# The second expert stage's weight pieces: a packed plan word, a rate of 64/24 per tile, and a lead of one

**Trace summary.** The page is one execution under the profiler, slowest core; times in us unless marked ns, Lnnn a source line. Parts: engine busy times, 40 slices in busy tenths (PEclk is TensorE's granted clock), DMA queues, the critical chain, the costliest instruction groups (busy, mean ns, idle before and its releaser), DMA issues. The chain is left out here.

```text
span 1133.5 us, 30597 instructions
## 1 busy us (share of the span) xinstructions
PE 1079.3 (95%) x7823; PEld 870.5 (77%) x7824; DVE 858.6 (76%) x2059; ACT 285.6 (25%) x549; POOL 379.0 (33%) x535
## 2 busy tenths in 40 slices
PE   5988998999999999999999999989989999999997
PEld 4777775888888888888888888864767888788875
DVE  2778686898989889988898889877675336666862
ACT  3566311222222222222222222221011212112121
POOL 2004442443443434433343343423033223232321
PEclk9799799999999999999999999999999999999999
DMA  8899925777777777777677766752477447777962
GB/s 319 314 377 369 329 101 188 205 215 192 200 196 203 205 201 199 202 198 187 191 203 194 208 197 177 194 142 33 151 241 221 144 147 220 242 229 255 299 211 90
DMA packets 117144, 237.73 MB, mean 210 GB/s; under 512 B 19683, under 2 KB 60819, under 8 KB 116986
## 3 DMA queue, kind: packets, MB, share of 16 engines
q1 hardware_dynamic: 36266, 104.43, 28.5%
q10 hardware_dynamic: 64304, 90.34, 24.7%
q0 software_dynamic: 16544, 42.61, 17.3%
HBM read 161.36 MB, written 76.75 MB: 210 GB/s over the span
## 5 line engine op out<-in xcount | busy, mean ns | idle before, releaser
L1603 PE MATMUL moe_ps_h<-weights,moe_x_hi 128*128 (+1 forms) x640 | 252.2, 394 | 5.9 <-DVE moe_h_turned L1726 4.0
L1603 PE MATMUL moe_ps_y<-weights,moe_h_hi 128*128 (+1 forms) x616 | 249.0, 404 | 6.2 <-ACT moe_h_hi L1683 4.5
L1604 PE MATMUL moe_ps_h<-weights,moe_x_hi 128*128 (+1 forms) x640 | 249.7, 390 | 0.0
L1604 PE MATMUL moe_ps_y<-weights,moe_h_hi 128*128 (+1 forms) x616 | 241.9, 393 | 0.0
L1447 DVE SCALAR_TENSOR_TENSOR moe_bank<-moe_weighed,cols_wide 128x512 f32<-128x512 f32 x306 | 201.8, 713 | 9.9 <-DMA moe_cols_rest<-gate_d 6.1
L1735 DVE SCALAR_TENSOR_TENSOR moe_h_lo<-moe_h_moved,moe_h_hi 128x256 fp32r<-128x256 f32 x308 | 110.4, 421 | 106.0 <-ACT moe_h_hi L1683 105.9
L1608 PE MATMUL moe_ps_h<-weights,moe_x_lo 128*128 (+1 forms) x640 | 171.5, 390 | 0.1
L149 DVE TENSOR_TENSOR weights<-stage,weights (+1 forms) x128 | 156.6, 1225 | 19.6 <-DVE weights L143 19.6
L1608 PE MATMUL moe_ps_y<-weights,moe_h_lo 128*128 (+1 forms) x616 | 152.1, 389 | 0.0
L1603 PEld LDWEIGHTS moe_ps_h<-weights,moe_x_hi 128*128 128x128 f32 x640 | 120.5, 188 | 37.0 <-issue 11.7
L1674 ACT ACTIVATE moe_x_hi<-moe_ps_x 128x512 fp32r<-128x512 f32 x82 | 49.2, 600 | 372.9 <-PE moe_ps_x L1596 306.3
(11 more groups left out here) (277 smaller groups left out, 1049.9 us busy)
## 6 DMA issues: line engine op xcount, KB each, us to landing
stage<-in_w SPq DMA_DIRECT2D x128, 512.0 KB, 4.7
h_d<-moe_h_turned ACTq DMA_DIRECT2D x80, 512.0 KB, 2.8
moe_h_moved<-h_d ACTq DMA_DIRECT2D x320, 128.0 KB, 3.5
v_sb<-in_v SPq DMA_DIRECT2D x24, 520.0 KB, 5.7
k_sb<-in_k SPq DMA_DIRECT2D x24, 368.0 KB, 5.9
x_d<-zero SPq DMA_DIRECT2D x27, 260.0 KB, 5.9
q_sb<-in_q SPq DMA_DIRECT2D x24, 256.0 KB, 4.6
x_d<-x_sb ACTq DMA_DIRECT2D x24, 256.0 KB, 5.9
```

What stands on the lines that cost most here:

```text
L1603: pe.matmul(out, a_hi, b_hi, start=(i == 0), stop=False)
L1604: pe.matmul(out, a_hi, b_lo, start=False, stop=False)
```

**Timings so far.**

| what | value |
|---|---|
| median of 3 runs | 1138.38 us (1135.97 to 1138.5) |
| profiled execution | 1135.16 us, span 1133.5 us, granted clock 0.98 |
| TensorE matmuls busy | 1079.3 us (95%) |
| VectorE busy | 858.6 us (76%) |
| high part of a piece (L143) | x124, mean 697 ns |
| low part of a piece (L149) | x128, mean 1225 ns |
| TensorE waits for `h_turned`, 740 to 1133 us | 4.0 us in 4 waits |
| TensorE busy, 840 to 880 us | 39.18 of 40 us |
| scatter traffic, 1115 to 1122 us (tile 24's) | 0.02 MB |
| scatter traffic, 1122 to 1133.5 us (those of tiles 25 and 26) | 0.41 MB; a full tile has 128 x 2 KB |

**Computes.**

```python
N, D, E, F = (3072, 512, 8, 1024)
logits = x @ w_gate
expert_idx = np.argmax(logits, axis=1)
probs = softmax(logits)
gate_w = probs[np.arange(N), expert_idx]
for e in range(E):
    mask = expert_idx == e
    h = np.maximum(x[mask] @ w1[e], 0.0)
    out[mask] = gate_w[mask, None] * (h @ w2[e])
```

**Change tried.** The second stage reads its plan as the first one does: one word for each tile, with three counts packed into it, in place of three separate loads. Its rate goes from 4 to 64/24 pieces a tile. The number of optional pieces in front of the turn goes from `rate // 2`, which was 2, to a `lead` of 1 (0 for the first stage, whose plan was the same without that operation).

```diff
--- before.py
+++ after.py
@@ -47,6 +47,7 @@
 LOGITS = E - 1
 FIRST_DOTS = 3
 RATE = NCHUNK * E / (2 * N // P)
+RATE2 = NCHUNK * E / (N // P)
 
 
 class Sems:
@@ -180,8 +181,7 @@
         self.before = sb("before", [P, self.cols + 1], I32)
         self.middle = sb("middle", [P, self.cols], I32)
         self.full = sb("full", [P, 2], I32)
-        if k == 2:
-            self.plan = sb("plan", [P, self.cols], I32)
+        self.plan = sb("plan", [P, self.cols], I32)
 
 
 class Attention:
@@ -1226,7 +1226,7 @@
             add_places(2)
             rows(routes.row[:, :], PLACES).then_inc(sem("routed"), 1)
             x.low_h(dve, 1, end=True)
-            piece_tables(dve, tt, step, routes, tables, RATE, 0, 0, sem("tabled"))
+            piece_tables(dve, tt, step, routes, tables, RATE, 0, 0, 0, sem("tabled"))
             m = x.tiles(dve)
             x.low_x(dve, 3)
             x.dots(dve, 0, 0, FIRST_DOTS)
@@ -1270,7 +1270,7 @@
             dve.sem_inc(sem("routed2"), 1)
             z.low_h(dve, 0)
             z.turn(dve, 1)
-            piece_tables(dve, tt, step, z.routes, tables2, 4, E * NCHUNK, NSTAGE, sem("tabled2"))
+            piece_tables(dve, tt, step, z.routes, tables2, RATE2, 1, E * NCHUNK, NSTAGE, sem("tabled2"))
             m = z.tiles(dve)
             z.low_x(dve, 2)
             z.vector_loop(dve, 1, m)
@@ -1325,7 +1325,7 @@
     step(dve.tensor_scalar(routes.place[:, :], k.within[:, :], float(PLACES - 1), None, ALU.min))
 
 
-def piece_tables(dve, tt, step, routes, k, rate, first_piece, ahead, tabled):
+def piece_tables(dve, tt, step, routes, k, rate, lead, first_piece, ahead, tabled):
 
 
     J, early, ex = k.cols, routes.early_tiles, k.ex8
@@ -1353,17 +1353,13 @@
     tt(k.after[:, 1:J + 1], k.after[:, 1:J + 1], k.need[:, :], ALU.max)
     step(dve.tensor_copy(routes.before[:, :], k.after[:, :]))
 
-    if routes.k == 1:
-        step(dve.scalar_tensor_tensor(out=k.room[:, :], in0=k.after[:, 0:J], scalar=float(rate // 2),
-                                      in1=k.after[:, 1:J + 1], op0=ALU.add, op1=ALU.min))
-    if routes.k == 2:
-        step(dve.tensor_tensor(routes.middle[:, :], k.need[:, :], k.after[:, 0:J], ALU.max))
-        step(dve.scalar_tensor_tensor(out=routes.plan[:, :], in0=routes.middle[:, :], scalar=256.0,
-                                      in1=routes.before[:, 0:J], op0=ALU.mult, op1=ALU.add))
-        dve.scalar_tensor_tensor(out=routes.plan[:, :], in0=routes.before[:, 1:J + 1], scalar=65536.0,
-                                 in1=routes.plan[:, :], op0=ALU.mult, op1=ALU.add).then_inc(tabled, 1)
-    else:
-        dve.tensor_tensor(routes.middle[:, :], k.need[:, :], k.room[:, :], ALU.max).then_inc(tabled, 1)
+    step(dve.scalar_tensor_tensor(out=k.room[:, :], in0=k.after[:, 0:J], scalar=float(lead),
+                                  in1=k.after[:, 1:J + 1], op0=ALU.add, op1=ALU.min))
+    step(dve.tensor_tensor(routes.middle[:, :], k.need[:, :], k.room[:, :], ALU.max))
+    step(dve.scalar_tensor_tensor(out=routes.plan[:, :], in0=routes.middle[:, :], scalar=256.0,
+                                  in1=routes.before[:, 0:J], op0=ALU.mult, op1=ALU.add))
+    dve.scalar_tensor_tensor(out=routes.plan[:, :], in0=routes.before[:, 1:J + 1], scalar=65536.0,
+                             in1=routes.plan[:, :], op0=ALU.mult, op1=ALU.add).then_inc(tabled, 1)
     dve.wait_ge(tabled, 1)
 
 
@@ -1745,13 +1741,9 @@
                 dve.nop(nofuse=True)
                 split_piece(dve, sem, self.weights, self.stage, (k & 15) + (k & 8), k & 3, k)
 
-    def counts(self, dve, t, *tables):
-        lo, hi = self.first * NCHUNK, (self.first + E + 1) * NCHUNK
-        return [self.table(dve, table, at, lo, hi) for table, at in tables]
-
     def planned(self, dve, t):
 
-        plan = dve.value_load(self.routes.plan[0:1, bass.ds(t, 1)], min_val=0, max_val=(E + 1) * NCHUNK * 65793)
+        plan = dve.value_load(self.routes.plan[0:1, bass.ds(t, 1)], min_val=0, max_val=2 * E * NCHUNK * 65793)
         return plan & 255, (plan >> 8) & 255, plan >> 16
 
     def add_vector_loop(self, dve, begin, m):
@@ -1788,10 +1780,10 @@
         self.dots(dve, m + 1, last=True)
 
     def vector_loop(self, dve, begin, m):
-        s, before, middle = self.s, self.routes.before, self.routes.middle
+        s = self.s
 
         def tile(t, end=False):
-            frm, mid, to = self.counts(dve, t, (before, t), (middle, t), (before, t + 1))
+            frm, mid, to = self.planned(dve, t)
 
             dve.wait_ge(s("l2_done"), t)
             dve.nop(nofuse=True)
@@ -1804,7 +1796,7 @@
         with dve.Fori(begin, m) as t:
             tile(t)
         tile(m, end=True)
-        frm, mid = self.counts(dve, m + 1, (before, m + 1), (middle, m + 1))
+        frm, mid, _ = self.planned(dve, m + 1)
 
         dve.wait_ge(s("l2_done"), m + 1)
         dve.nop(nofuse=True)
```

**Outcome.** New time over old: 1.0043, so close to no change.

The changed kernel takes 1139.71 us (median of 20 runs) where the kernel before takes 1136.78 us (20 runs). The ratio of the runs is 1.0043, 95% interval 1.0023 to 1.0063, which is 2.6 to 7.2 us slower, where 3.5 to 4 us faster was forecast. (The quotient of the two medians alone is 1.0026, inside that interval.) The profiled execution has a span of 1139.5 us against 1133.5.

What follows compares the result with a forecast made beforehand. TensorE was taken to pace the second expert stage as long as VectorE keeps up. 5.5 us gained and 2 lost made it 3.5 to 4 us faster: 1134.5 us, range 1130.5 to 1139.5.

Steps and rivals of the forecast that it cites:

- The gain up to tile 24: Second expert stage: fewer split pieces a tile and one value load instead of three give about 5.5 us back.
- The term of the eleven tiles before 1084.06 us: Second stage, transposes at 954.38 to 1084.06 us: 129.68 us where 124.85 would do, so 4.8 us lost today.
- The term of the startup and the tiles before them: Second stage, startup and tiles ahead of those eleven: about 1 us more lost today.
- the prediction's 10.2 us for such a tile: VectorE, second stage: at 1.92 us a piece the four-piece tile shrinks from 12.16 to about 10.2 us, below 11.35.
- The late last piece: After the loop: the last piece delays tile 25's second product some 5 us; next product's 2.61 us wait absorbs half; net 2 lost.
- The sum behind that start, 1118.5 us: VectorE, free after 1109.60 + 0.69 us, finishes two pieces, h's low half and the last piece at about 1118.5.
- The slow side: Late piece idles TensorE, both last products at lower clock: 5 us more tail, loop gain only 2: 1142 us; chance slower 0.08.

**Why the prediction was wrong.**

**The main cause.** The lower rate leaves the plan three pieces short when TensorE reaches expert 7. With 57 of 60 pieces split, the first product of tile 25 waits 9.87 us for VectorE, and the matmuls behind it run at the lower clock, 0.63 us each in place of 0.39. Between the transposes around it 24.39 us pass in place of 11.35. Those 13.04 us outweigh a gain of 8.0 us up to there. With the rate raised to 3.2 for the last tiles alone, so that 60 pieces are planned in time, the kernel took 0.9932 of the time before (interval 0.9896 to 0.9969) in place of 1.0043, with the packed word and the lead of one unchanged.

**The step that failed: who waits for the pieces that the lower bound forces.** The prediction walked the plan through and had its counts right, 60 pieces before tile 25 and 63 after it, and at most three in a tile. But it took the three of tile 24 like those of any other tile, as work that VectorE has time for, since such a tile takes it 10.2 us where TensorE needs 11.35. It asked which product needs a piece, and when, of the last piece alone. The plan's lower bound for tile t covers the first product of tile t+1, and TensorE was ready for that product 3.30 us before VectorE even began its own tile t, since VectorE first splits h, which hangs on the second product that just ended. The three pieces that the bound forced into tile 24 were thus paid on TensorE in full: 3.30 us once and 2.1 us for each. In the plan at rate 4 the bound never forced one, for it ran to the room's limit and had 60 pieces at the end of tile 22, with tile 23 to spare.

**Why the mean rate was too low.** 64/24 pieces a tile would do if the plan advanced in every tile: it has 12 pieces before tile 1, and 23 tiles at that rate would make 73 before tile 24, where 60 are due. But the room in the weight buffers stops it. Through the long run of expert 1's tiles it stands at 24 pieces in tiles 6 to 9, and in tiles 5, 11, 13 and 15 it has room for one piece only. That makes 16 pieces less, and leaves 57. From tile 16 on nothing holds it back, but at the same rate it cannot catch up: it reads 44 before tile 19, five tiles before 60 are due, and experts 4, 6 and 7 have only two tiles each.

**The gain up to tile 24: right in direction, mis-sized.** Forecast were 5.5 us, measured 8.0. The term of the eleven tiles before 1084.06 us was put at 4.8 us and came out as 3.48 (129.68 to 126.20 us). The term of the startup and the tiles before them was put at about 1 us and came out as 4.53, of which 3.39 us lie between the first products of tiles 1 and 4. Most of that are three waits of TensorE in the kernel before, 3.33 us together: 1.42 for the turned product, 1.38 for gathered rows and 0.53 that the profile calls issue, with nothing shown that was waited for. In the changed kernel 0.25 us of these is left, with the packed word alone 0.47. Timeline of TensorE in the kernel before:

```profile
831.79 0.49 PE L1603 MATMUL moe_ps_h<-weights,moe_x_hi 128*128 x1 [1.42 <-DVE moe_h_turned L1726]
...
838.87 0.66 PE L1596 MATMUL moe_ps_x<-ident,moe_xg 128*128 128x128 f32 x4 [1.38 <-DMA moe_xg<-x_d,moe_from_row]
...
840.06 0.50 PE L1603 MATMUL moe_ps_y<-weights,moe_h_hi 128*128 x1 [0.53 <-issue]
```

The prediction gave most of the gain to tiles that split fewer pieces. But with the packed word alone, at rate 4 and four pieces a tile, the stretch from the first product of tile 1 to that of tile 24 took 255.48 us, and 255.50 us with the whole change, against 263.51 before. One load in place of three took 0.95 us of idle time out of a four-piece tile on VectorE (12.16 to 11.21 us), just enough to bring it under TensorE's 11.35. Behind that, the lower rate won nothing more. Whether the lower rate with the three loads kept would have won as much by itself, as the prediction's 10.2 us for such a tile says, no run shows. The packed word alone made the kernel 0.9939 of the time before (interval 0.9912 to 0.9966).

**The late last piece: right, but over-priced against the kernel before.** Forecast were a start some 5 us later of the last but one product and a net 2 us. The sum behind that start, 1118.5 us, is about 1 us above its own terms: from 1110.29 us on, three pieces of 1.92 us and 1.43 us for the low half of h make 1117.5. The product waited 3.75 us for the piece, and from the first product of tile 26 to the end the kernel took 27.25 us in place of 26.56, a net 0.7 us, since the kernel before had a wait of 2.61 us and a stretch of slow matmuls of its own there. Against a kernel without the late piece the price is higher: with the rate raised for the last tiles that stretch took 22.31 us, and 26.86 us with the raised rate and the last piece alone made late again.

**The clock.** In the 5.5 us behind the wait of 9.87 us the granted clock was 0.50, the 1.2 GHz level, and 1.00, 2.4 GHz, a little later. These are two windows of the changed kernel (start:end, length, then busy time and instructions of TensorE, its weight loads, VectorE, ScalarE and GpSimd, then clock, DMA share and GB/s):

```profile
1092.50:1098.00 5.50, 5.50 (x13) 4.34 (x14) 0.00 (x0) 0.00 (x0) 0.00 (x0) 0.50 0.52 162
...
1101.00:1118.00 17.00, 17.00 (x81) 14.06 (x79) 9.74 (x15) 3.90 (x5) 4.45 (x9) 1.00 0.41 135
```

The Trainium skill, in the page "TensorE: Matmul & The Clock Gate", Part 1, names the same two levels for an idle and a busy engine; the trace agrees, with 0.50 and 1.00. Here the fall turned a wait of 9.87 us into a loss of 13.04.

**The slow side.** The prediction gave slower than 0.3% a chance of 0.08, with the late last piece as its only way there, at 1142 us. (Its own terms, 2 and 5 us lost and 2 gained on 1138.4, make 1143.4.) That piece was not the way: with the raised rate and it alone late the kernel took 0.9981 of the time before (interval 0.9950 to 1.0011), and with the forced pieces of tile 24 late too 1.0043.

What stays open: why the gathered rows come late in the first tiles of the kernel before, how much the lower rate or the lead of one would do without the packed word, and why the end of the stage is 3.35 us shorter with the packed word alone. And the run with only the last piece late stands too close to the kernel before to say on which side it lies.

**What to carry to other kernels.**

A lower bound in a plan of work is a deadline: ask which instruction stands at it, and when that starts against the engine that does the work. Work done only when the bound forces it, in the very step that needs it, is paid in full by the engine that waits. A mean rate has to be walked to the end of its plan, with the tiles in which it can't advance, and the last items want to be ahead by more than one step. And when a change has a cheap part and a clever part, measure the cheap one by itself: here three loads packed into one word gave by themselves a gain as large as any run had (0.9939), and the lower rate added to it only the loss.

**What the hardware showed unexpectedly.**

The length of TensorE's wait did not tell by itself whether its clock fell. Behind the waits of 9.87 and 3.75 us in the changed kernel, of 3.42 us in the run with only the last piece late, and of 2.61 us in the kernel before, matmuls of 0.63 us follow. Behind a wait of 3.36 us, in the run with the rate raised to 3.2 for the last tiles, the next one took 0.39 us, and the granted clock stayed at 1.00. Timeline of TensorE in the kernel before, behind its wait:

```profile
1121.53 0.50 PE L1603 MATMUL moe_ps_y<-weights,moe_h_hi 128*128 x1 [2.61 <-ACT moe_h_hi L1683]
...
1122.71 0.63 PE L1603 MATMUL moe_ps_y<-weights,moe_h_hi 128*128 x1
```

The other surprise is the size of what the profile calls idle by issue: two loads of counts fewer were worth about 0.95 us on VectorE in a four-piece tile, half the price of splitting a whole piece of 512 KB (697 + 1225 ns).
